# Attention with two token/channel blocks in one kernel: first loads, token-weight splits, and banks and order in the last pairs

### Which function is being tuned?

```python
scores = scale * q @ k.T                       # 32 heads, 576 x 576
scores = where(scores >= max(scores) - tau, scores, -1e9)
attn = exp(scores - max(scores)); attn /= attn.sum(-1) + 1e-9
x = (attn @ v)                                 # to 4 x 576 x 512
h = relu(x.T @ w_tok1) @ w_tok2                # 576 -> 256 -> 576
u = x + h.T
y = u + relu(u @ w_ch1) @ w_ch2                # 512 -> 1536 -> 512
h = relu(y @ w_in)                             # 512 -> 1024
conv = three taps of h along the positions, per channel
out = (h * sigmoid(conv)) @ w_out              # 1024 -> 512
```

### What was edited?

- The packed q and k are laid out with k first. The first load brings k and the first two tiles of q alone; the queue then waits until it has landed, and loads the rest. The value of `tau` is loaded by ScalarE's queue, ahead of everything there, and ScalarE's first table load no longer waits for tau.
- GpSimd splits `w_tok1` a tile per step in pair 1 (all five in a row before), and `w_tok2` in pairs 2 and 3 (both in pair 2 before).
- In pair 15 the second token product goes to score bank 3, and in step group 17 to `out_t`; both masks of tile 3 of pair 15 come before the copy of tile 4.
- The first `hidden` block is cut in two: the matmuls with the high part of u run before the turned output's tail in group 16, those with the low part after the first half of `mix_out`. The fourth block runs after the second token product of group 17.
- The warm-up matmuls at the start are 512 + 256 columns before the first scores, 512 + 512 before.

Unchanged lines between the changed ones are mostly left out.

```diff
     qk = [sA.put(f"qk{i}", [P, 2 * S + 2 * TAIL]) for i in range(2)]
-    qT = [x[:, 0:S] for x in qk]
-    kT = [x[:, S:2 * S] for x in qk]
+    kT = [x[:, 0:S] for x in qk]
+    qT = [x[:, S:2 * S] for x in qk]
     qd = [x[:, 2 * S:2 * S + 2 * TAIL] for x in qk]
...
         qk_loaded = [sem(f"qk_loaded{i}") for i in range(2)]
+        first_loaded = sem("first_loaded")
         v_loaded = [sem(f"v_loaded{i}") for i in range(2)]
...
+        def token_bank(at, i):
+
+            if i == 1 and at.k == PAIRS - 1:
+                return banks[3]
+            return out_t if i == 1 and at.k == PAIRS + 1 else mixed
+
         def slot_of(k, t):
...
-            load_qk(0, 0)
-            sp.dma_start(tau_in[:, :], tau.broadcast_to([P, 1])).then_inc(tau_loaded, DMA)
+            two_tiles = S + 2 * P
+            sp.dma_start(qk[0][:, 0:two_tiles], qk_in[0, :, 0:two_tiles]).then_inc(first_loaded, DMA)
+            sp.wait_ge(first_loaded, DMA)
+            sp.dma_start(qk[0][:, two_tiles:], qk_in[0, :, two_tiles:]).then_inc(qk_loaded[0], DMA)
             load_qk(1, 1)
...
             pool.wait_ge(set_once, 2)
-            def split_wt(kts):
-
-                pool.wait_ge(s_done, 2 * NT)
-                pool.wait_ge(wt_loaded, 3 * DMA)
-                for kt in kts:
-                    split_weight(wt1h[:, kt, :], wt1l[:, kt, :], wt1f[:, kt, :], wt_split)
+            def split_wt1(kt):
+
+                split_weight(wt1h[:, kt, :], wt1l[:, kt, :], wt1f[:, kt, :], wt_split)
+
+            def split_wt2(kt):
+
+                split_weight(wt2h[:, kt, :], wt2l[:, kt, :], wt2f[:, kt, :], wt_split)
...
                     round_x(at)
+                    if k == 3:
+                        split_wt2(1)
                     if not even and 5 <= k < PAIRS:
...
                 if k == 1:
-                    split_wt(range(NT))
-                if k == 2:
-                    for kt in range(KT):
-                        split_weight(wt2h[:, kt, :], wt2l[:, kt, :], wt2f[:, kt, :], wt_split)
-                if k == 1:
+                    pool.wait_ge(wt_loaded, 3 * DMA)
+                    for kt in range(FULL):
+                        scores_start(at, kt)
+                        split_wt1(kt)
                     pool.wait_ge(w1_loaded, KM * DMA)
...
                         round_w1(g // 2)
+                if k == 1:
+                    scores_start(at, 4)
+                    split_wt1(FULL)
+                if k == 2:
+                    scores_start(at, 4)
+                    split_wt2(0)
                 if at.mix or at.hid:
...
         def _(act):
+            nc.scalar.dma_start(tau_in[:, :], tau.broadcast_to([P, 1])).then_inc(tau_loaded, DMA)
             act.wait_ge(cleared, 2)
+            nc.scalar.activation(warm[:, :], ones[:, :], ACT.Exp)
             act.wait_ge(tau_used, 2)
-            nc.scalar.activation(warm[:, :], ones[:, :], ACT.Exp)
...
             def drain_hidden(at, i):
+                bank = token_bank(at, i)
                 act.wait_ge(tok_done, at.g - 2 + i)
-                nc.scalar.activation(h1h[:, i, :], mixed[:, 0:2 * P], ACT.Relu).then_inc(hid_hi, 1)
-                nc.scalar.activation(h1f[:, i, :], mixed[:, 0:2 * P], ACT.Relu).then_inc(hid_left, 1)
+                nc.scalar.activation(h1h[:, i, :], bank[:, 0:2 * P], ACT.Relu).then_inc(hid_hi, 1)
+                nc.scalar.activation(h1f[:, i, :], bank[:, 0:2 * P], ACT.Relu).then_inc(hid_left, 1)
...
                             drain_tail(at, 3)
-                        if PAIRS <= k < PAIRS + 2:
-                            unit(0, 3 * (k - PAIRS), 3 * (k - PAIRS) + 1)
+                        if k == PAIRS:
+                            unit(0, 0, 1)
                     if s == 4:
...
                             unit(0, 1, 2)
+                        if k == PAIRS + 1:
+                            unit(0, 3, 4)
...
                     ahead = one and s == 2 and at.k % 2 == 1 and at.k >= 3
+                    last = ahead and at.k == PAIRS - 1
                     if ahead:
-                        mask(one, (0,))
+                        mask(one, (0, 1) if last else (0,))
                     if two:
...
                         invert_sums(at)
-                    if one:
+                    if one and not last:
                         mask(one, (1,) if ahead else (0, 1))
...
                 halves = [slice(c * HALF, (c + 1) * HALF) for c in range(2)]
-                if t == 0:
+                if t == 0 and k == 0:
+                    pe.wait_ge(first_loaded, DMA)
+                elif t == 0 or NT * k + t == 2:
                     pe.wait_ge(qk_loaded[par], LOADS * (g // 2 + 1))
...
                 if k >= 4 and k % 2 == 0:
-                    pe.wait_ge(hid_left, g - 2)
+                    pe.wait_ge(hid_left, g - 3 if k == PAIRS else g - 2)
...
                     if k == 3:
-                        pe.wait_ge(wt_split, NT + KT)
+                        pe.wait_ge(wt_split, NT)
                     pe.wait_ge(x_split, g - 1)
...
                         pe.wait_ge(short_x, g)
-                else:
+                elif k == PAIRS - 1:
+                    pe.wait_ge(max_done, tiles_to(g, FULL))
+                elif k < PAIRS:
                     pe.wait_ge(hid_left, g - 2)
-                    if at.units:
-                        pe.wait_ge(tails_drained, TAILS * (g + 1))
+                    pe.wait_ge(tails_drained, TAILS * (g + 1))
+                bank = token_bank(at, i)
                 n = 0
...
                     for wt, x in ((wt1h, xh), (wt1l, xh), (wt1h, xl)):
-                        mm = nc.tensor.matmul(mixed[:, 0:2 * P], wt[:, kt, i * P:(i + 1) * P], x[:, kt, :],
+                        mm = nc.tensor.matmul(bank[:, 0:2 * P], wt[:, kt, i * P:(i + 1) * P], x[:, kt, :],
                                               start=(n == 0), stop=(n == 3 * NT - 1))
...
                 if i == 0 and 0 in halves:
+                    if k == 4:
+                        pe.wait_ge(wt_split, NT + KT)
                     pe.wait_ge(tok_lo, g - 2)
...
-            def hidden(n):
+            def hidden(n, low=(False, True)):
                 m, c = divmod(n, KC)
...
                 xh_m, xl_m = u_buffers(m)
-                if n == 0:
+                if n == 0 and False in low:
                     pe.wait_ge(max_done, TILES * PAIRS)
...
                     pe.wait_ge(h3_lo, n - 3)
-                if m == 0:
+                if m == 0 and False in low:
                     pe.wait_ge(w1_split, c + 1)
...
                 for i, (kt, wt, x) in enumerate(terms):
+                    if (x is xl_m) not in low:
+                        continue
                     if n == 0 and i == 2 * KM:
...
                                           start=(i == 0), stop=(i == 3 * KM - 1))
-                mm.then_inc(hidden_done, 1)
+                if True in low:
+                    mm.then_inc(hidden_done, 1)
...
                     if s == 2:
+                        if k == PAIRS:
+                            hidden(0, (False,))
                         if at.pv:
...
                             mix_out(at, 0, (0,))
+                        if k == PAIRS:
+                            hidden(0, (True,))
                         if k == PAIRS + 1:
...
                             mix_out(at, 0, (1,))
-                        if PAIRS <= k < PAIRS + 2:
-                            hidden(3 * (k - PAIRS))
                     if at.pv and s == 4:
...
                         mix_hidden(at, 1)
+                        if k == PAIRS + 1:
+                            hidden(3)
                     if at.mix and s == 4:
...
-            def keep_busy(n):
-
-                for _ in range(n):
-                    nc.tensor.matmul(mixed[:, :], uy_pair[:, 0, 0:P], uy_pair[:, 1, 0:BANK])
+            def keep_busy(columns):
+
+                nc.tensor.matmul(mixed[:, 0:columns], uy_pair[:, 0, 0:P], uy_pair[:, 1, 0:columns])
...
             pe.wait_ge(zeros_set, 1)
-            keep_busy(2)
+            keep_busy(BANK)
+            keep_busy(BANK // 2)
             for i in range(2):
                 scores((0, 0, i))
-                keep_busy(1)
+                keep_busy(BANK)
             pe.wait_ge(ident_made, 1)
...
     v_tail = crossed(v[:, :, main:s, :].reshape(pairs, 2 * (s - main), d))
-    laid = {'qk': np.concatenate([q, k, crossed(q[:, :, main:s])], 2),
+    laid = {'qk': np.concatenate([k, q, crossed(q[:, :, main:s])], 2),
             'v': np.concatenate([v_main, v_tail[:, :, None, :]], 2), 'tau': np.asarray(inputs['tau']).reshape(1, 1)}
```

### What does the profiler show before the change?

The page is one execution under the profiler, slowest core; times in us unless marked ns, Lnnn a source line. Parts: engine busy times, 40 slices in busy tenths (PEclk is TensorE's granted clock), DMA queues, the critical chain, the costliest instruction groups (busy, mean ns, idle before and its releaser), DMA issues.

```text
span 834.0 us, 15190 instructions
## 1 busy us (share of the span) xinstructions
PE 815.2 (98%) x5656; PEld 666.9 (80%) x5656; DVE 416.3 (50%) x829; ACT 412.6 (49%) x914; POOL 255.2 (31%) x202
## 2 busy tenths in 40 slices
PE   8989999999999999899999999999999999999998
PEld 4657777777777767788888888888999899898996
DVE  6888888787878857211211211211215719065380
ACT  5878888888888882120211210211115637265561
POOL 0161223232323334530200200300481717338170
PEclk9999999999999999999999999999999999999999
DMA  8411111111121122000000000000410010100101
GB/s 261 122 48 49 50 48 47 47 47 47 64 78 47 18 66 87 1 1 1 0 1 1 1 0 1 1 0 1 152 51 2 1 51 1 50 13 0 50 0 63
DMA packets 20906, 32.70 MB, mean 39 GB/s; under 512 B 4416, under 2 KB 11136, under 8 KB 20864
## 3 DMA queue, kind: packets, MB, share of 16 engines
q1 hardware_dynamic: 20864, 32.13, 11.9%
HBM read 27.41 MB, written 4.72 MB: 39 GB/s over the span
## 4 chain that ended last, share of the span: by engine, by line
PE 93%; DVE 3%; issue 1%; DMA 1%; ACT 1%; POOL 0%; SPq 0%; DVEq 0%; POOLq 0%; ACTq 0%
PE score L1248 18%; PE score L1363 12%; PE score L1044 8%; PE out_t L1263 4%; PE turn_y L1263 4%; PE turn_x L1263 4%; PE mixed L1263 4%; PE out_t L1139 4%; PE out_t L1348 4%; PE mixed L1139 4%; PE mixed L1191 3%; PE turn_x L1070 3%; PE turn_y L1348 3%; PE mixed L1348 3%; PE turn_x L1348 3%; DVE prob L900 2%
## 5 line engine op out<-in xcount | busy, mean ns | idle before, releaser
L966 DVE SCALAR_TENSOR_TENSOR h<-score,h 128x512 fp32r<-128x512 f32 (+1 forms) x60 | 38.3, 638 | 243.5 <-ACT h L728 243.5
L728 ACT ACTIVATE h<-score 128x512 fp32r<-128x512 f32 (+1 forms) x60 | 33.3, 555 | 250.5 <-PE score L1248 250.5
L882 DVE TENSOR_SCALAR_CACHE_REDUCE negs<-score,neg_scale 128x576 f32<-128x576 f32 x144 | 112.7, 816 | 44.2 <-PE score L1044 33.2
L900 DVE SCALAR_TENSOR_TENSOR prob<-negs,thresh,exps 128x576 f32<-128x576 f32 x144 | 127.5, 914 | 7.8 <-PE out_t L1124 5.8
L624 ACT ACTIVATE exps<-negs,neg_max 128x576 f32<-128x576 f32 x144 | 105.9, 774 | 2.0 <-DVE negs L882 1.2
L1044 PE MATMUL score<-qk 64*128 64x288 f32 x512 | 85.3, 430 | 2.8 <-DVE negs L882 2.2
L1248 PE MATMUL score<-uh,w1l 128*128 128x512 f32 (+1 forms) x240 | 86.9, 368 | 0.0
L1248 PE MATMUL score<-uh,w1h 128*128 128x512 f32 (+1 forms) x240 | 86.8, 368 | 0.0
L1248 PE MATMUL score<-ul,w1h 128*128 128x512 f32 (+1 forms) x240 | 86.8, 368 | 0.0
L592 POOL TENSOR_TENSOR zl<-z,zh 128x512 fp32r<-128x512 f32 x32 | 54.2, 1694 | 98.7 <-ACT zh_t L820 98.7
L1044 PEld LDWEIGHTS score<-qk 64*128 64x128 f32 x512 | 47.0, 186 | 29.0 <-issue 13.0
(11 more groups left out here) (184 smaller groups left out, 1955.0 us busy)
## 6 DMA issues: line engine op xcount, KB each, us to landing
qk<-in_qk SPq DMA_DIRECT2D x16, 640.0 KB, 3.9
vm<-in_v SPq DMA_DIRECT2D x16, 320.0 KB, 4.2
result<-ostage SPq DMA_DIRECT2D x16, 256.0 KB, 2.1
w1f<-in_moe_w_ch SPq DMA_DIRECT2D x4, 768.0 KB, 11.0
w2f<-in_moe_w_ch SPq DMA_DIRECT2D x4, 768.0 KB, 7.6
wif<-in_moe_w_in SPq DMA_DIRECT2D x1, 2048.0 KB, 7.9
wof<-in_moe_w_out SPq DMA_DIRECT2D x8, 256.0 KB, 2.6
wt2f<-in_moe_w_tok SPq DMA_DIRECT2D x1, 576.0 KB, 9.8
```

The source lines that it names most:

```text
L882: nc.vector.tensor_scalar(negs[:, i, h, :].rearrange("p (c s) -> p c s", c=2), raw_of[h], neg_scale[:, 0:1], None, ALU.mult, ALU.min, accu ...
L900: nc.vector.scalar_tensor_tensor(out=prob[:, i, h * S:(h + 1) * S], in0=negs[:, i, h, :], scalar=thresh[:, i, h:h + 1], in1=exps[i][:, h, ...
```

### How long did it take before?

| | |
|---|---|
| time, median of 3 (lowest, highest) | 836.92 us (836.47, 837.16) |
| the profiled execution | 835.85 us, span 834.0 us |
| TensorE busy | 815.2 us, 98% |
| VectorE, ScalarE, GpSimd busy | 50%, 49%, 31% |
| chain that ended last, by engine | PE 93%, DVE 3%, issue 1%, DMA 1%, ACT 1% |
| attention pairs | to about 312 us of the span |

### What was expected?

The prediction took the start (VectorE idle until tau, then the chain) and the last pairs (TensorE's waits) as bound by something other than TensorE's work: 1.7 + 3.6 = 5.3, so 836.9 becomes 831.6 us, range 829.8 to 834.0.

### What happened to the run time?

Faster: a run takes 1.1% less time than it did.

The kernel after takes 827.84 us (median of five, 827.41 to 828.44) against 836.92 (also of five, 836.47 to 837.16): 9.1 us less, a ratio of 0.9893 with a 95% interval of 0.988 to 0.9907. The forecast was 831.6 with a range down to 829.8: the direction was right, the size was not. The span of the profiled execution falls from 834.0 to 826.0 us; TensorE's busy time is nearly the same, 814.2 us after and 815.2 before.

What follows compares the result with a forecast made beforehand.

Steps and rivals of the forecast that it cites:

- the splits: Token weights split a tile per step: moves GpSimd work that had ended in time; counted as zero.
- the last pairs: Last pairs: another bank, halved first hidden block and later fourth block remove TensorE's waits; 3.8 us, taken as 3.6.
- the start: Smaller first load, tau on its own queue: VectorE's first copy 2.0 us earlier, less 0.3 for third tile; 1.7 us.
- The rival that the prediction had named: Split load delays third tile and first pair; GpSimd's spread splits slow masks in pairs 1 and 2; near 840 us; slower 0.03.
- the four waits of TensorE: Last pairs: waits for drained hidden tile 0.8 us, attention output 0.9, drained half of u 0.5, GpSimd's low part 1.6.
- The feared late third tile: Start: the rest of q follows only after the first part has landed, making the third tile late; priced at 0.3 us.
- The strongest way to the other side: Split load delays third tile and first pair; spread splits slow masks in pairs 1 and 2, 4 us each; near 840; slower 0.03.

### Why was the prediction wrong: the splits were priced at zero?

The kernel became 9.1 us faster (836.92 to 827.84 us), 5.3 were forecast. The parts are 3.4 us from GpSimd's weight splits and 5.0 from the last pairs, each measured by itself, and 0.7 from the start, as the difference of two kernels that have the new last pairs. The largest single part is the last pairs; the error of the forecast is the splits.

**The splits (forecast 0, measured 3.4).** The prediction said that spreading the token-weight splits only moves GpSimd work which had ended in time. It had: but while it ran it lay over VectorE's masks in pair 2. Three of them took 1.20, 1.87 and 1.81 us instead of 0.81 (the last one because the stretched mask ahead of it pushed it under GpSimd's next operation), and TensorE waited for them, 1.3 us at the longest. This is what cost the time: with the spread splits alone the kernel took 833.46 us instead of 836.91; with the splits put back into the finished kernel it took 831.18 instead of 827.84. With w_tok2's splits alone moved it took 834.65, so at least two thirds of the gain are pair 2's.

Two effects make the 3.4. One is the longer masks: among executions with a full granted clock, measured side by side, the kernel before takes about 835.6 us and the kernel with spread splits 833.5, 2.1 us; the traces give 2.2. The other is the clock, and it is in part inferred. 47 of 55 executions of the kernel before had a mean clock of 0.995 to 0.998 and took 836.3 to 838.2 us; the eight with 1.000 took 835.5 to 836.3. With the spread splits all five had 0.999 or more, and eight of ten with w_tok2's splits alone moved. Traces of other kernels that keep the row of w_tok2 show where such a mean can come from: in four of five the granted clock falls to its lower level right behind the wait for the long masks (in the fifth it fell elsewhere). One such fall costs 1.0 to 1.1 us in the three traces that have no other, and 1.3 us lie between the medians of the two kinds. No execution of the kernel before with the lower mean was traced. The one that was, 835.85 us against a median of 836.92, was of the kind without the fall; the gap of 1.1 us between profile and median stood in the table, and the prediction did not explain it.

The rival that the prediction had named put the clash of splits and masks on the wrong side: it feared that the change would cause it, where the change took it away. The longest masks beside GpSimd's timeline show it in the trace of the kernel before.

The Trainium skill, in "TensorE: Matmul & The Clock Gate", section "HAM oscillation — how this bites in real kernels", describes a kernel that waits for its loads again and again and goes on at the lower clock after each wait; by that a wait costs more than its length. The traces here agree for waits of 0.5 and 1.3 us on masks: the fall behind them cost 1.0 to 1.1 us more.

**The last pairs (forecast 3.6, measured 5.0 timed and 4.8 in the trace).** The mechanism was right: the four waits of TensorE vanish, and no new one appears. The size was off, since the term was the sum of the listed waits (0.84 + 0.92 + 0.50 + 1.61 = 3.87 us), shaved to 3.6. A wait is listed from the end of one matmul to the start of the next; matmuls that follow each other directly overlap: in the token product each is listed with 0.28 us and starts 0.12 us after the one before. With only the bank of one token product changed, one wait of 0.84 us went and TensorE reached its next mark 1.06 us earlier, of which 0.91 lie at that place. Four waits gave 4.83, some 0.24 each above the list.

**The start (forecast 1.7, measured 0.7; 1.06 and 0.96 between the first copies in two pairs of traces).** The prediction let the scores begin at about 5.05 us and VectorE's first copy at 5.8, 0.75 us later. The scores did begin at 4.99, but the copy needs all eight matmuls of the first tile (1.24 us before, 1.64 after) and started 0.2 us behind their end, at 6.79; VectorE had waited 1.55 us for them. The step that failed here is the overlap: by its numbers the sum kept the distance from tau to the copy (0.77 us) and left out the length of the scores. In the profiled executions those first scores took between 1.24 and 2.29 us at a granted clock of 1.00. Before, waiting for tau hid that; now it is in the path. The feared late third tile cost nothing: VectorE's third copy comes 2.89 us behind the first, as before.

**What brought the start in.** Not tau's queue by itself: alone it made the kernel slower, 838.41 us; the next load then stood directly behind the first, and q and k came at 6.46 instead of 5.65 us. Holding the queue until the first load has landed counted: with it the small first load served TensorE at 4.99 us, without it at 5.87 (828.28 us against 827.84), and one whole load with the hold at 5.53 (828.65 us). The shorter warm-up has a share that no run separates: in the kernel before TensorE's warm-up matmuls end at about 5.7 us, after at about 5.1, so with the old warm-up an earlier load could not have brought the scores to 4.99.

**The strongest way to the other side** (late third tile, slower masks in pairs 1 and 2) did not come. Masks were still stretched in pairs 1 and 3, by up to 1.0 us, but moving the splits away from them changed nothing (827.89 us): TensorE's waits for masks stayed at 1.4 us, 1.5 with the stretches.

### What carries over to other kernels?

Work on a helper engine that "ends in time" is not free: look for operations of the engine in the chain that take longer than their equals, and see what GpSimd does in those microseconds; one that is stretched can push the next under another clash. When the profiled execution is faster than the median of the times, ask what the other executions have (here, most likely, a fall of the granted clock behind one wait) before pricing from it. A wait that vanished between matmuls was worth what is listed and some 0.2 us more, and the first load came 0.9 us earlier when nothing was issued behind it until it had landed.

### What was not expected of the hardware?

- One wait of 1.3 us and one of 0.5 in a kernel that keeps TensorE 98% busy were enough for the granted clock to fall afterwards. Four traces show it, at a cost of 1.0 to 1.1 us in the three that have no other fall; two traces with the same waits do not, and the mean clocks suggest it for 47 of 55 executions of the kernel before.
- The scores of the first tile took 1.24, 1.64 or 2.29 us (and values between) in different executions although the granted clock in the profile is 1.00 there. In the run with tau's queue alone also the two warm-up instructions behind them took 2.08 us, 1.12 in most others. That TensorE had not reached its full speed is likely, but no row shows it.
- A load of 426 KB that was issued first served TensorE 0.9 us later when more loads stood behind it in the same queue (5.87 against 4.99 us), and one of 655 KB likewise (6.46 against 5.53).
